# One tile for the high and low parts of a head's last 64 keys: attention and two gated blocks on one core

## The chip, the cores and the metric

The kernel runs on one core of one Trainium2 chip. The metric is the device time of one execution in microseconds (us), lower is better. Engines are named as in the profile: PE is TensorE, DVE is VectorE, ACT is ScalarE, POOL is GpSimd, SP is the engine whose queue issues all the DMAs here.

## The reference

Three stages follow each other. The change touches the first alone.

```python
# attention: q, k, v are (4, 8, 576, 64) = (batch, heads, seq, head_dim)
scores = scale * np.matmul(q, k.transpose(0, 1, 3, 2))
thresh = np.max(scores, axis=-1, keepdims=True) - tau
scores = np.where(scores >= thresh, scores, -1000000000.0)
scores = scores - np.max(scores, axis=-1, keepdims=True)
attn = np.exp(scores)
attn = attn / (np.sum(attn, axis=-1, keepdims=True) + 1e-09)
out = np.matmul(attn, v)
...
x = out as (2304, 512); x = (x @ w_a) * (x @ w_b) @ w_out       # d_ff 1536
h = x @ w_in; solu = h * softmax(h); out = layernorm(solu) * g_ln @ w_out   # d_ff 1024
```

## The kernel before

**Number format.** Everything that PE multiplies is split into a high part (the value copied into the type fp32r) and a low part (the value less its high part, again fp32r). A product of two such numbers is made of three matmuls: high with high, low with high, high with low.

**Attention by pairs of heads.** The 32 heads are worked in 16 pairs. A head has 576 keys, 4.5 tiles of 128, so a pair has 9 tiles of 128 keys (`SLOTS`), numbered s = 0 to 8. Tiles 0 to 3 are keys of the pair's first head, tiles 5 to 8 of its second, and tile 4 (`MID`) holds the last 64 keys of the first head in partitions 0 to 63 and the first 64 of the second in 64 to 127. For each tile the kernel does, in steps s = 0 to 8 of every pair:

- `scores` (PE, 4 matmuls, 8 for tile 4) for the tile s of the next pair, and `score_max` on DVE (L826): its row maxima. Both heads' maxima go over `high_max` (ACT), `low_max` (POOL, L537), `turn_max` (DVE, L834) and two DMAs into an operand of the next product.
- `scores_t` (PE, 4 or 8 matmuls) for tile s of this pair: scores with keys on partitions, less the maximum. It goes to one of two places in PSUM, so it waits until `mask` of tile s-2 is done.
- `exps` (ACT, L600): exp into `prob[:, s % 3]`. Because `prob` has 3 places, it waits until the low part of tile s-3 has been taken from the same place.
- `mask` (DVE, L840): zero where the score is under the threshold. It is issued one step later, behind `score_max` of that step.
- `high_probs` (ACT, L607): `p_hi`, one copy of 128x576. `low_probs` (POOL, L529): `p_lo = prob - p_hi`. Both in step s+1. Both have 6 places.
- `values` (PE, L1104): the products of v and the probabilities, with a column of ones so that the sums of the probabilities come out too. A head has t = 0 to 4 tiles, each with parts 0 (`v_hi` with `p_hi`), 1 (`v_lo` with `p_hi`) and 2 (`v_hi` with `p_lo`), each part two matmuls: 30 matmuls for a head. For tile 4 both heads make all three parts; the 64 rows of v that belong to the other head are zeros, in the array that the host lays out and in the column of ones.
- `copy_head` (ACT, L614): the finished head goes from PSUM (`o_ps`, one place for all heads) to `head_sb`. The first value product of the next head waits for it.

**Order.** Every engine's order is written out by hand. PE's products are dealt over the steps by three tables; a step's products stand behind its `scores` and `scores_t`:

```python
prev = [((1, 0), (1, 1), (1, 2), (2, 0)), ((2, 1), (2, 2), (3, 0), (3, 1)),
        ((3, 2), (4, 0), (4, 1), (4, 2))]
first = {3: ((0, 0), (0, 1), (0, 2), (1, 0)), 4: ((1, 1),), 5: ((1, 2), (2, 0), (2, 1), (2, 2)),
         6: ((3, 0), (3, 1), (3, 2)), 7: ((4, 0), (4, 1), (4, 2))}
second = {8: ((0, 0), (0, 1), (0, 2))}
```

`first` is the first head, `second` and then `prev` (steps 0 to 2 of the next pair) the second head. ACT calls in step 3 `copy_head` of the previous pair's second head and in step 8 that of the first head, both ahead of that step's `exps`; `high_probs(s-1)` stands behind `exps(s)`. POOL's order is: `low_max` in steps 0 and 5, `split_v` (`v_lo`, L521) in steps 1 and 6, and behind these `low_probs(s-1)`. DVE's order is `score_max(s)`, `mask(s-1)`, then `turn_max` in steps 0 and 5, `low_qk` (L817) in steps 2 and 7, `invert` in step 6.

`used_up(i, e, s, back)` is the count of `pv_done` at which the tile `back` places before s has been used by all its products.

Of the kernel before, what the change touches and what calls it, by code (L numbers as in the profile page):

```python
# [18 lines left out]
ALU = mybir.AluOpType  # L19
# [16 lines left out]
def build_program(nc, qkT, v_tiles, tau, w_a, w_b, w_o, w_in, w_out, g_col, eye, out):  # L36
# [35 lines left out]
    with outer:  # L72
# [209 lines left out]

            return (*pair_at(i, e + 1), s)

        def used_up(i, e, s, back):

            s -= back
            if s < 0:
                i, e, s = *pair_at(i, e - 1), s + SLOTS
            return (SLOTS + 1) * (2 * i + e) + (s + 1 if s < MID else s + 2)  # L290
# [208 lines left out]
        @block.gpsimd  # L499
        def _(pool):  # L500

            ones, side = slice(D, D + 1), slice(REST, P)
            jobs = [(qx[D:P, 0, :], 0.0), (qx[D:P, 1:ROLL, :], 0.0), (zeros[:, :], 0.0),
                    (ops[:, :, 0::2, S:WIDE], 0.0), (ops[:, :, 1::2, 0:REST], 0.0), (guard[:, :], 0.0),
                    (v_hi[:, :, :, ones], 1.0), (v_lo[:, :, :, ones], 0.0)]
            assert len(jobs) == CONSTS
            for n, (place, value) in enumerate(jobs):

                at_least(pool, consts_set, n)
                pool.memset(place.bitcast(F32), value).then_inc(consts_set, 1)  # L510
            pool.wait_ge(consts_set, CONSTS)

            pool.memset(guard[D:D + 1, :], 1e-9).then_inc(consts_set, 1)
            pool.memset(v_hi[REST:P, 0, MID, ones].bitcast(F32), 0.0).then_inc(consts_set, 1)
            pool.memset(v_hi[0:REST, 1, 0, ones].bitcast(F32), 0.0).then_inc(consts_set, 1)
            pool.wait_ge(consts_set, CONSTS + 3)

            def split_v(i, j):
                h = i * ROLL + j
                pool.wait_ge(v_hi_set, h + 1)  # L520
                pool.tensor_tensor(v_lo[:, j % 2, :, 0:D], v_raw[:, j % 2, :, :],  # L521
                                   v_hi[:, j % 2, :, 0:D].bitcast(F32), ALU.subtract).then_inc(v_lo_set, 1)

            def low_probs(i, e, s):
                n = number(i, e, s)
                r = (SLOTS * e + s) % RP
                pool.wait_ge(p_hi_done, n + 1)
                at_least(pool, pv_done, used_up(i, e, s, RP))
                pool.tensor_tensor(p_lo[:, r, :], prob[:, s % RAW, :], p_hi[:, r, :].bitcast(F32),  # L529
                                   ALU.subtract).then_inc(p_lo_done, 1)  # L530

            def low_max(i, j):
                h = i * ROLL + j
                pool.wait_ge(max_hi_done, h + 1)
                at_least(pool, max_turned, h)
                e, first = j // 2 % 2, MID * (j % 2)
                pool.tensor_tensor(max_cols[:, LOW:LOW + NT], neg_max[:, e, first:first + NT],  # L537
                                   max_cols[:, 0:NT].bitcast(F32), ALU.subtract).then_inc(max_split, 1)

            def step(i, e):  # L540
                for s in range(SLOTS):
                    ni, ne = pair_at(i, e + 1)
                    if s == 0:
                        low_max(i, 2 * e + 1)
                    if s == MID + 1 and exists(ni, ne):
                        low_max(ni, 2 * ne)
                    if s == 1:
                        split_v(i, 2 * e)
                    if s == 6:
                        split_v(i, 2 * e + 1)  # L550
                    if s > 0:
                        low_probs(i, e, s - 1)
                    elif not (isinstance(i, int) and 2 * i + e == 0):
                        low_probs(*pair_at(i, e - 1), SLOTS - 1)

            low_max(0, 0)
            for e in range(2):
                step(0, e)
            with pool.Fori(1, heads // ROLL - 1) as i:
                for e in range(2):  # L560
                    step(i, e)
            last = heads // ROLL - 1
            for e in range(2):
                step(last, e)
            low_probs(last, 1, SLOTS - 1)

            pool.wait_ge(y_done, NCH * NF)
            pool.memset(halfpow[:, :], -0.5).then_inc(half_set, 1)  # L568
            pool.wait_ge(half_set, 1)

            def rstd(i, j):
                n = i * 2 + j
                pool.wait_ge(var_done, n + 1)
                pool.tensor_tensor(small[:, 3:4], small[:, 2:3], halfpow[:, :], ALU.pow).then_inc(rstd_done, 1)

            with pool.Fori(0, NTT // 2) as i:
                for j in range(2):
                    rstd(i, j)
# [3 lines left out]
        def _(act):  # L582
# [13 lines left out]
            def exps(i, e, s):  # L596
                n, ps = number(i, e, s), st_ps[(SLOTS * e + s) % 2]
                act.wait_ge(st_done, n + 1)
                at_least(act, p_lo_done, n + 1 - RAW)
                act.activation(halves(prob[:, s % RAW, :]), ps[:, :, 0:HALF], ACT.Exp,  # L600
                               scale=SCALE).then_inc(exp_done, 1)

            def high_probs(i, e, s):
                n, r = number(i, e, s), (SLOTS * e + s) % RP
                act.wait_ge(mask_done, n + 1)
                at_least(act, pv_done, used_up(i, e, s, RP))
                act.activation(p_hi[:, r, :], prob[:, s % RAW, :], ACT.Copy).then_inc(p_hi_done, 1)  # L607

            def copy_head(i, j):
                h = i * ROLL + j  # L610
# [33 lines left out]
            def step(i, e):  # L644
                for s in range(SLOTS):
                    ni, ne = pair_at(i, e + 1)
                    if s == 3 and not (isinstance(i, int) and 2 * i + e == 0):
                        pi, pe = pair_at(i, e - 1)
                        copy_head(pi, 2 * pe + 1)
                    if s == 0:  # L650
                        high_max(i, 2 * e + 1)
                    if s == MID + 1 and exists(ni, ne):
                        high_max(ni, 2 * ne)
                    if s == SLOTS - 1:
                        copy_head(i, 2 * e)
                    exps(i, e, s)
                    if s > 0:
                        high_probs(i, e, s - 1)
                    elif not (isinstance(i, int) and 2 * i + e == 0):
                        high_probs(*pair_at(i, e - 1), SLOTS - 1)  # L660
                    if s == 0:
                        high_v(i, 2 * e)
                    if s == 5:
                        high_v(i, 2 * e + 1)
                    mi, me = pair_at(i, e + 2)
                    if s == 1 and exists(mi, me):
                        high_qk(mi, 2 * me)
                    if s == 6 and exists(mi, me):
                        high_qk(mi, 2 * me + 1)
                    if isinstance(i, int) and 2 * i + e == PAIRS - 1:  # L670
                        early(s)
# [6 lines left out]
            high_qk(0, 1)  # L678
            act.wait_ge(first_ops, FIRST_OPS)
            high_qk(0, 2)  # L680
            act.wait_ge(consts_set, CONSTS + 3)

            act.wait_ge(short_max, 1)
            act.activation(max_cols[:, 0:NT], neg_max[:, 0, 0:NT], ACT.Copy).then_inc(max_hi_done, 1)
# [373 lines left out]
        def _(pe):  # L1058
# [31 lines left out]
            def values(i, e, side, *parts):  # L1090

                for t, part in parts:
                    s = t + MID * side
                    n, r = number(i, e, s), (SLOTS * e + s) % RP
                    if (t, part) == (0, 0):
                        pe.wait_ge(v_lo_set, PAIR * (2 * i + e) + side + 1)
                        at_least(pe, head_out, PAIR * (2 * i + e) + side)
                    if part == 2:
                        pe.wait_ge(p_lo_done, n + 1)
                    elif part == 0:  # L1100
                        pe.wait_ge(p_hi_done, n + 1)
                    v, p = v_lo if part == 1 else v_hi, p_lo if part == 2 else p_hi
                    for b in range(2):
                        ins = pe.matmul(o_ps[0:D + 1, b, 0:HALF], v[:, side, t, :], p[:, r, b * HALF:(b + 1) * HALF],  # L1104
                                        start=(t == 0 and part == 0), stop=(t == NT - 1 and part == 2))
                    if part == 2:
                        ins.then_inc(pv_done, 1)

            def up(c, f, split=False, pieces=range(2 * NK)):
# [14 lines left out]
                if pieces[-1] == 2 * NK - 1:  # L1124
                    ins.then_inc(ab_done, 1)

            prev = [((1, 0), (1, 1), (1, 2), (2, 0)), ((2, 1), (2, 2), (3, 0), (3, 1)),
                    ((3, 2), (4, 0), (4, 1), (4, 2))]
            first = {3: ((0, 0), (0, 1), (0, 2), (1, 0)), 4: ((1, 1),), 5: ((1, 2), (2, 0), (2, 1), (2, 2)),
                     6: ((3, 0), (3, 1), (3, 2)), 7: ((4, 0), (4, 1), (4, 2))}  # L1130
            second = {8: ((0, 0), (0, 1), (0, 2))}

            def step(i, e):
                final = isinstance(i, int) and 2 * i + e == PAIRS - 1
# [193 lines left out]
```

## Time and profile before

| | us |
|---|---|
| median of 3 runs | 1016.99 (1016.47 to 1020.85) |
| the profiled execution | 1015.74 |
| its span, first to last instruction | 1013.6 |
| PE busy | 975.0 |
| DVE, ACT, POOL busy | 536.9, 415.4, 256.3 |

Attention fills about the first 345 us, the first gated block runs to about 806 us, the second to the end. The execution outside the span takes 2.1 us. The rows of the trace on which the prediction rests stand further down.

### The profile page before, as it was taken

The numbers are of one execution on the slowest core, as the hardware profiler recorded it, in microseconds if no ns is written. First come the engines' busy times: TensorE is split into PE (matmuls) and PEld (weight loads), VectorE is DVE, ScalarE is ACT, GpSimd is POOL, SyncE is SP. The second block draws the span as 40 slices with busy tenths as digits, with TensorE's granted clock in tenths as the row PEclk, the third lists the DMA queues.
The fourth block names the chain that finished last, engine by engine and source line by source line (L and its number), as shares of the span: only waits on it lengthen the run. The fifth ranks groups of instructions, "written<-read, shape, count | busy, mean of one in ns | idle before, by whom it ended". The sixth has DMA issues, their size and how long they took to land.

```text
span 1013.6 us, 16645 instructions
## 1 busy us (share of the span) xinstructions
PE 975.0 (96%) x5844; PEld 924.3 (91%) x5844; DVE 536.9 (53%) x863; ACT 415.4 (41%) x739; POOL 256.3 (25%) x242
## 2 busy tenths in 40 slices
PE   5999999999998999999999999999999999999997
PEld 4999999999997999999999999999999878888886
DVE  7787878777877654321321321221223676655664
ACT  3677767777776644211211211211212422223321
POOL 3777777777777400000000000000000000000000
PEclk9999999999999999999999999999999999999999
DMA  7566666666663343210010010000020200000000
GB/s 184 148 157 156 147 152 156 161 148 150 150 151 85 108 144 108 62 32 1 1 31 0 0 31 0 0 0 0 0 83 1 82 21 21 21 21 23 28 21 31
DMA packets 51566, 71.31 MB, mean 70 GB/s; under 512 B 14552, under 2 KB 24920, under 8 KB 51536
## 3 DMA queue, kind: packets, MB, share of 16 engines
q1 hardware_dynamic: 51536, 70.94, 27.0%
q8 instruction: 16, 0.26, 0.1%
q14 instruction: 14, 0.11, 0.0%
HBM read 33.25 MB, written 5.32 MB: 38 GB/s over the span
## 4 chain that ended last, share of the span: by engine, by line
PE 91%; issue 4%; DMA 1%; SPq 1%; DVE 1%; ACT 1%; POOL 0%; POOLq 0%; DVEq 0%; ACTq 0%
PE PS L1104 12%; PE PS L1121 10%; PE PS L1123 10%; PE PS L1122 10%; PE PS L1067 8%; PE PS L1069 8%; PE PS L1191 5%; PE PS L1189 5%; PE PS L1190 5%; PE PS L1248 3%; PE PS L1250 3%; PE PS L1249 3%; PE PS L1224 3%; PE PS L1222 3%; PE PS L1223 3%
## 5 line engine op out<-in xcount | busy, mean ns | idle before, releaser
L529 POOL TENSOR_TENSOR p_lo<-prob,p_hi 128x576 fp32r<-128x576 f32 x144 | 210.1, 1460 | 80.4 <-ACT p_hi L607 79.2
L1067 PE MATMUL PS<-ops 128*128 128x288 f32 x642 | 179.2, 301 | 15.9 <-DVE ops L902 6.8
L1121 PE MATMUL PS<-x_hi,w_ab_rolled 128*128 128x384 f32 x576 | 192.5, 334 | 1.6 <-issue 1.6
L1123 PE MATMUL PS<-x_hi,w_ab_rolled 128*128 128x384 f32 x576 | 192.4, 334 | 0.0
L1122 PE MATMUL PS<-x_lo,w_ab_rolled 128*128 128x384 f32 x576 | 192.4, 334 | 0.0
L1069 PE MATMUL PS<-ops 128*128 128x288 f32 x642 | 176.2, 296 | 0.0
L941 DVE TENSOR_TENSOR gate<-gate,PS 128x384 f32<-128x384 f32 x72 | 39.9, 554 | 253.5 <-ACT gate L707 253.5
L707 ACT ACTIVATE gate<-PS 128x384 f32<-128x384 f32 x72 | 35.4, 492 | 268.7 <-PE PS L1123 268.7
L1067 PEld LDWEIGHTS PS<-ops 128*128 128x128 f32 x642 | 121.4, 189 | 21.0 <-issue 8.1
L826 DVE TENSOR_REDUCE neg_max<-PS 128x1 f32<-128x576 f32 x144 | 107.6, 749 | 47.4 <-PE PS L1069 46.4
L1069 PEld LDWEIGHTS PS<-ops 128*128 128x128 f32 x642 | 121.6, 189 | 0.0
L607 ACT ACTIVATE p_hi<-prob 128x576 fp32r<-128x576 f32 x144 | 98.6, 684 | 51.1 <-DVE prob L840 42.2
L840 DVE SCALAR_TENSOR_TENSOR prob<-PS,neg_tau,prob 128x576 f32<-128x576 f32 x144 | 116.2, 807 | 2.7 <-ACT prob L600 2.7
L568 POOL MEMSET halfpow<- 128x1 f32 x1 | 0.1, 104 | 448.0 <-PE PS L1191 448.0
L1121 PEld LDWEIGHTS PS<-x_hi,w_ab_rolled 128*128 128x128 f32 x576 | 108.2, 188 | 1.8 <-issue 1.8
L1122 PEld LDWEIGHTS PS<-x_lo,w_ab_rolled 128*128 128x128 f32 x576 | 108.1, 188 | 0.0
L1123 PEld LDWEIGHTS PS<-x_hi,w_ab_rolled 128*128 128x128 f32 x576 | 108.1, 188 | 0.0
L600 ACT ACTIVATE prob<-PS 128x576 f32<-128x576 f32 x144 | 92.9, 645 | 35.5 <-PE PS L1069 30.9
L1189 PE MATMUL PS<-g_hi,w_od 128*128 128x384 f32 x288 | 96.2, 334 | 0.0
L1190 PE MATMUL PS<-g_lo,w_od 128*128 128x384 f32 x288 | 96.2, 334 | 0.0
L1191 PE MATMUL PS<-g_hi,w_od 128*128 128x384 f32 x288 | 96.2, 334 | 0.0
L1104 PE MATMUL PS<-p_hi,v_hi 128*65 128x288 f32 x320 | 68.8, 296 | 13.7 <-issue 13.6
(91 smaller groups left out, 1530.5 us busy)
## 6 DMA issues: line engine op xcount, KB each, us to landing
qk_raw<-qkT_dram SPq DMA_DIRECT2D x32, 288.0 KB, 3.1
ops<-qk_hi SPq DMA_DIRECT2D x62, 144.0 KB
ops<-qk_hi SPq DMA_DIRECT2D x31, 288.0 KB
ops<-qk_lo SPq DMA_DIRECT2D x62, 144.0 KB
v_raw<-v_tiles_dram SPq DMA_DIRECT2D x32, 160.0 KB, 2.5
xT<-head_sb SPq DMA_DIRECT2D x32, 144.0 KB, 3.2
out_dram<-o_sb SPq DMA_DIRECT2D x18, 256.0 KB, 2.0
stage<-inverse_dram SPq DMA_DIRECT2D x20, 192.0 KB, 3.9
```

What stands on the lines that cost most here:

```text
L529: pool.tensor_tensor(p_lo[:, r, :], prob[:, s % RAW, :], p_hi[:, r, :].bitcast(F32), ALU.subtract).then_inc(p_lo_done, 1)
L826: dve.tensor_reduce(out=neg_max[:, e, s:s + 1], in_=ps[:, :, 0:HALF], axis=AX_XY, op=ALU.max, negate=True).then_inc(max_done, 1)
L840: dve.scalar_tensor_tensor(out=p, in0=ps[:, :, 0:HALF], scalar=neg_tau[:, 0:1], in1=p, op0=ALU.is_ge, op1=ALU.mult).then_inc(mask_done, 1)
L1067: pe.matmul(ps[:, b, 0:HALF], weights[0][:, r, own], moving[0][:, r, cols], start=(n == 0), stop=False)
L1069: ins = pe.matmul(ps[:, b, 0:HALF], weights[1][:, r, own], moving[1][:, r, cols], start=False, stop=(n == len(parts) - 1))
L1104: ins = pe.matmul(o_ps[0:D + 1, b, 0:HALF], v[:, side, t, :], p[:, r, b * HALF:(b + 1) * HALF], start=(t == 0 and part == 0), stop=(t == N ...
L1121: pe.matmul(bank, w[:, 0, :], x_hi[:, k, :], start=(k == 0), stop=False)
L1122: pe.matmul(bank, w[:, 0, :], x_lo[:, k, :], start=False, stop=False)
L1123: ins = pe.matmul(bank, w[:, 1, :], x_hi[:, k, :], start=False, stop=(k == NK - 1))
L1189: pe.matmul(bank, w[:, 0, :], g_hi[:, f % 2, :], start=(f == 0), stop=False)
L1190: pe.matmul(bank, w[:, 0, :], g_lo[:, f % 2, :], start=False, stop=False)
L1191: ins = pe.matmul(bank, w[:, 1, :], g_hi[:, f % 2, :], start=False, stop=(f == NF - 1))
```

## The change

Tile 4 gets another layout. For the first head, place r of `p_hi` holds the high part of its 64 keys in partitions 0 to 63 and their low part in 64 to 127. For the second head, place r of `p_lo` holds the high part in partitions 64 to 127 and the low part in 0 to 63. The array of v repeats a head's 64 rows in both halves instead of zeros. So one product with `v_hi` takes in the high and the low part together, and one with `v_lo` is the second: two parts in place of three, for each of the two heads. The other tiles stay as they are. The two memsets of the ones column go.

What it takes: `high_probs(4)` is two copies of 64x576, one into each tensor. `low_probs(4)` is two subtractions of 64x576, each of which reads one half of the partitions and writes the other, with a wait on POOL's own count between them and behind them; the first starts when both copies are done. The counts of `p_hi` and `p_lo` rise by two for tile 4, and `parts_to` (the former `used_up`) is used for them as well.

The tables of PE's products are dealt anew, with `(4, 2)` and the second head's `(0, 2)` gone. On ACT `exps(s)` now comes first in a step; `copy_head` stands between `exps` and `high_probs`, in step 2 in place of 3 and in step 7 in place of 8.

```diff
@@ low_probs on POOL
-                n = number(i, e, s)
                 r = (SLOTS * e + s) % RP
-                pool.wait_ge(p_hi_done, n + 1)
-                at_least(pool, pv_done, used_up(i, e, s, RP))
-                pool.tensor_tensor(p_lo[:, r, :], prob[:, s % RAW, :], p_hi[:, r, :].bitcast(F32),
-                                   ALU.subtract).then_inc(p_lo_done, 1)
+                done = parts_to(i, e, s)
+                pool.wait_ge(p_hi_done, done)
+                at_least(pool, pv_done, parts_to(i, e, s, RP))
+                p, hi = prob[:, s % RAW, :], p_hi[:, r, :]
+                if s != MID:
+                    pool.tensor_tensor(p_lo[:, r, :], p, hi.bitcast(F32), ALU.subtract).then_inc(p_lo_done, 1)
+                else:
+                    a, b, other = slice(0, REST), slice(REST, P), p_lo[:, r, :]
+                    at_least(pool, p_lo_done, done - 2)
+                    pool.wait_ge(max_split, PAIR * (2 * i + e) + (3 if exists(*pair_at(i, e + 1)) else 2))
+                    pool.tensor_tensor(hi[b, :], p[a, :], hi[a, :].bitcast(F32), ALU.subtract).then_inc(p_lo_done, 1)
+                    pool.wait_ge(p_lo_done, done - 1)
+                    pool.tensor_tensor(other[a, :], p[b, :], other[b, :].bitcast(F32), ALU.subtract).then_inc(p_lo_done, 1)
+                    pool.wait_ge(p_lo_done, done)
@@ exps and high_probs on ACT
-                at_least(act, p_lo_done, n + 1 - RAW)
+                at_least(act, p_lo_done, parts_to(i, e, s, RAW))
...
-                act.activation(p_hi[:, r, :], prob[:, s % RAW, :], ACT.Copy).then_inc(p_hi_done, 1)
+                p = prob[:, s % RAW, :]
+                if s != MID:
+                    act.activation(p_hi[:, r, :], p, ACT.Copy).then_inc(p_hi_done, 1)
+                else:
+                    for part, n in ((p_hi, 0), (p_lo, REST)):
+                        own = slice(n, n + REST)
+                        act.activation(part[own, r, :], p[own, :], ACT.Copy).then_inc(p_hi_done, 1)
@@ step on ACT
-                    if s == 3 and not (isinstance(i, int) and 2 * i + e == 0):
-                        pi, pe = pair_at(i, e - 1)
-                        copy_head(pi, 2 * pe + 1)
...
-                    if s == SLOTS - 1:
+                    exps(i, e, s)
+
+                    if s == 2 and not (isinstance(i, int) and 2 * i + e == 0):
+                        pi, pe = pair_at(i, e - 1)
+                        copy_head(pi, 2 * pe + 1)
+                    if s == SLOTS - 2:
                         copy_head(i, 2 * e)
-                    exps(i, e, s)
@@ values on PE
-                    if part == 2:
-                        pe.wait_ge(p_lo_done, n + 1)
+                    v, p = v_lo if part == 1 else v_hi, p_lo if part == 2 else p_hi
+                    last = 1 if s == MID else 2
+                    if s == MID:
+                        p = p_lo if side else p_hi
+                        pe.wait_ge(p_lo_done, parts_to(i, e, s) - 1 + side)
+                    elif part == 2:
+                        pe.wait_ge(p_lo_done, parts_to(i, e, s))
@@ the tables
-            prev = [((1, 0), (1, 1), (1, 2), (2, 0)), ((2, 1), (2, 2), (3, 0), (3, 1)),
-                    ((3, 2), (4, 0), (4, 1), (4, 2))]
+            prev = [((1, 1), (1, 2), (2, 0), (2, 1)), ((2, 2), (3, 0), (3, 1), (3, 2)), ((4, 0), (4, 1), (4, 2))]
...
-                     6: ((3, 0), (3, 1), (3, 2)), 7: ((4, 0), (4, 1), (4, 2))}
-            second = {8: ((0, 0), (0, 1), (0, 2))}
+                     6: ((3, 0), (3, 1), (3, 2)), 7: ((4, 0), (4, 1))}
+            second = {8: ((0, 0), (0, 1), (1, 0))}
@@ v on the host
-            vt = np.zeros((B * H // 2, 2, full + P, D), np.float32)
-            vt[:, 0, :S] = vp[:, 0]
-            vt[:, 1, full + P - S:] = vp[:, 1]
+            ends = [list(range(S)) + list(range(full, S)), list(range(S - full)) + list(range(S))]
+            vt = np.stack([vp[:, n, rows] for n, rows in enumerate(ends)], axis=1)
```

## Rows read from the trace of the kernel before

**Rows 1.** The page: busy time of each engine, share of the span, instructions.

```profile
PE 975.0 (96%) x5844; PEld 924.3 (91%) x5844; DVE 536.9 (53%) x863; ACT 415.4 (41%) x739; POOL 256.3 (25%) x242
```

**Rows 2.** Busy time in a stretch (start:end, length, PE, PEld, DVE, ACT, POOL, clock, DMA).

```profile
28.80:288.10 259.30, 248.07 (x1825) 240.90 (x1824) 205.42 (x299) 191.44 (x338) 194.25 (x170) 1.00 0.64 152
```

**Rows 3.** Waits of PE, 46 to 286 us (total, times, longest).

```profile
PE PS L1104 <- issue: 10.8, 25, 0.5
```

**Rows 4.** Timeline of PE, one pair (start, duration; idle before in brackets).

```profile
205.82 0.45 PE L1104 MATMUL PS<-p_hi,v_hi 128*65 128x288 f32 x2 [0.41 <-issue]
...
216.98 0.45 PE L1104 MATMUL PS<-p_hi,v_hi 128*65 128x288 f32 x2 [0.48 <-issue]
...
218.33 0.30 PE L1067 MATMUL PS<-ops 128*128 128x288 f32 x1
...
222.55 0.32 PE L1067 MATMUL PS<-ops 128*128 128x288 f32 x1
...
225.76 0.45 PE L1104 MATMUL PS<-p_hi,v_hi 128*65 128x288 f32 x2 [0.39 <-issue]
```

**Rows 5.** Chain that ended last: value products back to back (start, duration).

```profile
31.36 1.06 PE PS L1104 x8
```

**Rows 6.** Timeline of ACT, the same pair.

```profile
211.61 0.69 ACT L607 ACTIVATE p_hi<-prob 128x576 fp32r<-128x576 f32 x1 [0.42 <-PE PS L1104]
...
215.01 0.63 ACT L600 ACTIVATE prob<-PS 128x576 f32<-128x576 f32 x1
...
216.16 0.72 ACT L614 ACTIVATE head_sb<-PS,guard 65x576 f32<-65x576 f32 x1
...
222.53 0.69 ACT L607 ACTIVATE p_hi<-prob 128x576 fp32r<-128x576 f32 x1 [0.63 <-DVE prob L840]
...
224.94 0.72 ACT L614 ACTIVATE head_sb<-PS,guard 65x576 f32<-65x576 f32 x1
```

**Rows 7.** Timeline of POOL, the same pair.

```profile
212.45 1.44 POOL L529 TENSOR_TENSOR p_lo<-prob,p_hi 128x576 fp32r<-128x576 f32 x1 [0.26 <-ACT p_hi L607]
213.84 0.80 POOL L521 TENSOR_TENSOR v_lo<-v_raw,v_hi 128x320 fp32r<-128x320 f32 x1
214.69 1.44 POOL L529 TENSOR_TENSOR p_lo<-prob,p_hi 128x576 fp32r<-128x576 f32 x1
216.43 1.60 POOL L529 TENSOR_TENSOR p_lo<-prob,p_hi 128x576 fp32r<-128x576 f32 x1 [0.30 <-ACT p_hi L607]
219.09 1.43 POOL L529 TENSOR_TENSOR p_lo<-prob,p_hi 128x576 fp32r<-128x576 f32 x1 [1.07 <-ACT p_hi L607]
220.48 0.20 POOL L537 TENSOR_TENSOR max_cols<-neg_max,max_cols 128x5 fp32r<-128x5 f32 x1
```

**Rows 8.** Timeline of DVE, the same pair.

```profile
212.23 0.21 DVE L834 STREAM_TRANSPOSE max_turn<-max_cols 128x32 f32<-128x32 f32 x1 [0.73 <-POOL max_cols L537]
...
215.38 1.37 DVE L817 TENSOR_TENSOR qk_lo<-qk_raw,qk_hi 128x576 fp32r<-128x576 f32 x1
...
217.33 0.81 DVE L840 SCALAR_TENSOR_TENSOR prob<-PS,neg_tau,prob 128x576 f32<-128x576 f32 x1
...
220.82 0.21 DVE L834 STREAM_TRANSPOSE max_turn<-max_cols 128x32 f32<-128x32 f32 x1 [0.81 <-POOL max_cols L537]
...
221.61 0.81 DVE L840 SCALAR_TENSOR_TENSOR prob<-PS,neg_tau,prob 128x576 f32<-128x576 f32 x1
```

**Rows 9.** Groups of POOL by shape: a low part, and memsets.

```profile
L529 POOL TENSOR_TENSOR p_lo<-prob,p_hi 128x576 fp32r<-128x576 f32 x144 | 210.1, 1460 | 80.4 <-ACT p_hi L607 79.2
...
L510 POOL MEMSET ops<- 64x1920 f32 x1 | 1.7, 1698 | 0.1
L510 POOL MEMSET ops<- 128x512 f32 x2 | 1.1, 528 | 0.1
```

**Rows 10.** Timeline of ACT in the prologue: a copy of 64 partitions.

```profile
4.50 0.68 ACT L675 ACTIVATE ops<-qk_hi 64x576 fp32r<-64x576 f32 x1
```

**Rows 11.** One line of DVE: shortest, median and longest (ns).

```profile
L817 DVE TENSOR_TENSOR qk_lo<-qk_raw,qk_hi x31: 748/1244/1369, 7.1 to 295.2; 128x576 fp32r<-128x576 f32 x31
```

More of the change, by code:

```diff
@@ L283, in early_tile, with parts_to @@
             return (*pair_at(i, e + 1), s)
-        def used_up(i, e, s, back):
+        def parts_to(i, e, s, back=0):
             s -= back
@@ L500, in _ @@
         def _(pool):
-            ones, side = slice(D, D + 1), slice(REST, P)
+            ones = slice(D, D + 1)
             jobs = [(qx[D:P, 0, :], 0.0), (qx[D:P, 1:ROLL, :], 0.0), (zeros[:, :], 0.0),
@@ L513, in _ @@
             pool.memset(guard[D:D + 1, :], 1e-9).then_inc(consts_set, 1)
-            pool.memset(v_hi[REST:P, 0, MID, ones].bitcast(F32), 0.0).then_inc(consts_set, 1)
-            pool.memset(v_hi[0:REST, 1, 0, ones].bitcast(F32), 0.0).then_inc(consts_set, 1)
-            pool.wait_ge(consts_set, CONSTS + 3)
+            pool.wait_ge(consts_set, CONSTS + 1)
             def split_v(i, j):
@@ L605, in high_probs @@
                 act.wait_ge(mask_done, n + 1)
-                at_least(act, pv_done, used_up(i, e, s, RP))
-                act.activation(p_hi[:, r, :], prob[:, s % RAW, :], ACT.Copy).then_inc(p_hi_done, 1)
+                at_least(act, pv_done, parts_to(i, e, s, RP))
+                p = prob[:, s % RAW, :]
[5 more added lines that the diff above has]
+                        act.activation(part[own, r, :], p[own, :], ACT.Copy).then_inc(p_hi_done, 1)
             def copy_head(i, j):
@@ L680, in _ @@
             high_qk(0, 2)
-            act.wait_ge(consts_set, CONSTS + 3)
+            act.wait_ge(consts_set, CONSTS + 1)
             act.wait_ge(short_max, 1)
@@ L1093, in values @@
                     s = t + MID * side
-                    n, r = number(i, e, s), (SLOTS * e + s) % RP
+                    r = (SLOTS * e + s) % RP
                     if (t, part) == (0, 0):
@@ L1097, in values @@
                         at_least(pe, head_out, PAIR * (2 * i + e) + side)
-                    if part == 2:
-                        pe.wait_ge(p_lo_done, n + 1)
+                    v, p = v_lo if part == 1 else v_hi, p_lo if part == 2 else p_hi
[5 more added lines that the diff above has]
+                        pe.wait_ge(p_lo_done, parts_to(i, e, s))
                     elif part == 0:
-                        pe.wait_ge(p_hi_done, n + 1)
-                    v, p = v_lo if part == 1 else v_hi, p_lo if part == 2 else p_hi
+                        pe.wait_ge(p_hi_done, parts_to(i, e, s))
                     for b in range(2):
                         ins = pe.matmul(o_ps[0:D + 1, b, 0:HALF], v[:, side, t, :], p[:, r, b * HALF:(b + 1) * HALF],
-                                        start=(t == 0 and part == 0), stop=(t == NT - 1 and part == 2))
-                    if part == 2:
+                                        start=(t == 0 and part == 0), stop=(t == NT - 1 and part == last))
+                    if part == last:
                         ins.then_inc(pv_done, 1)
```

## The prediction

> **What bounds the kernel now.** I read the page first: PE is busy 975.0 us, no other engine over 537 [rows 1]. The change touches attention alone, so I asked for the busy times of a stretch of 13 alike pairs: of 259.3 us PE has 248.1, DVE 205.4, POOL 194.3, ACT 191.4 [rows 2]. PE is the bound, but no engine is far off: POOL has 5.0 us left in each pair of 19.94 us (205.82 to 225.76 [rows 4]), ACT 5.2, DVE 4.1. Next the waits of PE: one kind, 25 times, 10.8 us together [rows 3]; the timeline shows what it is, the first value product of a head, 0.48 us in step 8 and 0.39 in step 3 [rows 4]. It waits for `copy_head`: that begins at 216.16, takes 0.72 and ends at 216.88, the product starts at 216.98; the other ends at 225.66, the product starts at 225.76 [rows 6]. So a pair has about 0.9 us that a better order could give back.
>
> Then I read the other engines in the order of their queues, since each wait there stands in front of all behind it. DVE shows the second limit: `turn_max` waits at 212.23 and 220.82 for POOL's `low_max`, and from 212.23 to the end of `mask(7)` at 218.14 DVE has no pause [rows 8]. PE's `scores_t(0)` of the next pair needs that mask and starts at 218.33; its `scores_t(2)` needs `mask(0)`, which ends at 222.42, and starts at 222.55 [rows 4, 8]. Behind PE's two visible gaps there is thus a DVE chain with 0.13 to 0.19 us to spare, and in front of that chain stands POOL.
>
> **The change part by part.**
>
> *Products.* Four matmuls go per pair. Eight take 1.06 us back to back, 0.1325 each [rows 5]: 0.53 us per pair, 8.5 for 16 pairs, if PE is what each pair waits for.
>
> *High part of tile 4 on ACT.* Two copies of 64 partitions for one of 128. A copy of 64x576 took 0.68 us [rows 10] against 0.69 for 128x576 [rows 6], so partitions are not what is paid for: the second copy starts about 0.59 after the first (the spacing of copies that follow each other) and costs ACT that 0.59. They run at 211.61 and 212.20, the second ends at 212.88. ACT has 5.2 us free, and `exps(6)` behind them moves by 0.6 without DVE noticing, whose queue is full there. Cost on the path through ACT: nothing. But POOL starts its low parts only behind both: before, 0.15 us after the copy (212.30 to 212.45 [rows 6, 7]), now at 213.03.
>
> *Low part of tile 4 on POOL.* Two subtractions of 64x576 where one of 128x576 took 1.44 [rows 7] (mean 1.46 [rows 9]). The trace has none on 64 partitions. The nearest rows are memsets: 1920 columns on 64 partitions took 1698 ns, 512 columns on 128 took 528, 0.88 and 1.03 ns a column [rows 9]. Time goes by columns; half the partitions save nothing. Bounds for the half: 0.72 (if partitions did count) to 1.60 (the longest low part in this pair); I take 1.44. The wait for its own count between them I put at 0.06. So: 213.03 to 214.47, 214.53 to 215.97. POOL's extra work is 1.5 us per pair out of 5.0 free, but not where it is free.
>
> *Who waits for that.* First, `exps(7)`: it reuses the place of tile 4 in `prob`, and began at 215.01 with `p_lo(4)` done at 213.89 [rows 6, 7], 1.1 us to spare. Now it begins at 216.05. `copy_head` stands directly behind it: 0.58 later, 216.63 to 217.35, and PE's product of the second head starts at 217.45, 0.47 later than before [rows 4], although PE came 0.26 earlier (two matmuls fewer in step 7). This half of the pair loses. `mask(7)` would start at 217.33 anyway and is not moved; `p_lo` of tile 4 is there for PE in time.
>
> Second, POOL's queue. Before, it paused 0.30 and 1.07 us between `p_lo(4)` and `low_max` [rows 7]; it started 0.58 late and has 1.5 more, so it is now late itself. From 215.97 without a pause: `v_lo` 0.85 (213.84 to 214.69), then tiles 5, 6 and 7 at 1.40 to 1.45 with about 0.1 for `exps(8)`, which waits for tile 5: `low_max` at 221.15 in place of 220.48. `turn_max` and `score_max(1)` follow, `mask(0)` ends at 223.07 (before 222.42), `scores_t(2)` starts at 223.12 (before 222.55), `p_hi(0)` at 223.17 (before 222.53 [rows 6]).
>
> *The head copied earlier.* Here the new order pays. Behind `p_hi(0)` come `qk_hi` and `exps(2)`, 0.58 each, and now `copy_head`, without `p_hi(1)` in front of it. It starts at 224.93 (before 224.94), PE's first product at 225.75 (before 225.76). From there all is as before, so a pair takes 19.93 us against 19.94: the four products and the better order are just used up by POOL's lateness. DVE's part of step 3 and the moved `p_hi(1)` have their users over 1 us later and cost nothing.
>
> *One price is still open: the port.* `low_qk` took 0.75 us at its shortest and 1.37 here [rows 8, 11]: it was issued at 215.38 while `p_lo(5)` ran, and ended 0.62 after that did (216.13); the low part that began during it took 1.60 instead of 1.44 [rows 7]. The two get in each other's way. After the change `low_qk` still comes at 215.38, and POOL's `v_lo` is issued just as `p_lo(4)` ends at 215.97, with `low_qk` already in line. What POOL loses lies between 0 (it slips in first) and 0.62 (it stands until `low_qk` is done). Every bit goes down the chain above to PE. I take the middle, 0.3.
>
> The Trainium skill (SBUF — State Buffer, section "SBUF: two separate sides") says of this pair of engines that the port is an exclusive lock and the one that comes second is blocked for the whole instruction. By that rule it would be the full 0.62 in each pair.
>
> *The rest.* The two memsets of the prologue and the array of v (same size) cost or save nothing. In the last pair PE has four products fewer (0.5 us) and POOL up to 1.5 us more shortly before the end; I put that at zero, within 0.7 either way. The gated blocks are untouched.
>
> *Sum.* About 14 pairs show the pattern. 14 x (0.30 - 0.01) = +4.1 us on the profiled 1015.74: 1019.8. The median of the runs lies 1.25 us above the profiled execution: 1021.
>
> **Rivals.**
>
> *As meant: faster.* If POOL's halves were cheap, the gaps would go until DVE's chain binds. In the first half `scores_t(0)` can't start before 218.19 (`mask(7)`), 0.14 gained; in the second the gap with its lag behind the copy (about 0.5) and two matmuls (0.26) go. That is 0.88 per pair, 12 us: 1005. For it: the gaps are real. Against it: the halves would have to take about 0.8 us each. The bound of 0.5% (5 us, about what runs of this kernel can tell from no change) needs a pair 0.36 shorter, so 0.65 less from POOL: halves of 1.11 us, or of 1.27 if the port costs nothing. 27 in 100, since a half was never measured.
>
> *POOL late, port cheap: no change.* The middle case with a port price of 0 to 0.35 gives 1017 to 1022. Together with mixed cases 33 in 100. That the change does nothing at all isn't possible: 64 matmuls go.
>
> *Slower than forecast.* A full block of 0.62: 14 x 0.61 = 8.5, 1025.5. If the halves, which write other partitions than they read, cost 1.60 each, another 0.3 per pair: 1030. It decides as soon as POOL loses over 0.37 per pair. Slower by over 0.5%, all cases: 40 in 100.
>
> **How the numbers follow.** The likeliest case is that POOL's chain sets the pair; its own range is 1016 to 1026 (chance 0.55). Eight in ten needs part of the faster case: 1006 to 1029. Faster 0.27, same 0.33, slower 0.40. The forecast of 1021 lies just inside "same".
>
> **What would show it.** (1) POOL's rows in 64x576: 1.44 us or not. (2) `exps(7)` with idle time ended by POOL's low part, about 1 us a pair. (3) PE's gap in step 8 longer than 0.48, the one in step 3 shorter than 0.39 but with waits for `mask(0)` before it. (4) POOL without pause from the halves to `low_max`, and DVE idle at the second `turn_max` well over 0.81. (5) `v_lo` after the halves longer than 0.80 by what the port costs. (6) Pairs of about 20.2 us. The forecast is wrong if (1) comes in near 1 us, or if PE finds its heads copied in step 8.

## The result: slower, and by more than forecast

| | median, us | runs |
|---|---|---|
| before | 1016.73 | 1015.15 to 1020.85 |
| changed | 1039.84 | 1039.31 to 1041.38 |
| ratio | 1.0223 | 95% interval 1.0191 to 1.0256 |

The forecast was 1021, in a range up to 1029. The change costs 23 us, of which the forecast had four. The page of the changed kernel (busy time by engine; granted clock in forty slices):

```profile
PE 982.4 (95%) x5780; PEld 924.3 (89%) x5780; DVE 534.6 (51%) x863; ACT 424.0 (41%) x755; POOL 280.3 (27%) x256
...
PEclk9999999999998999999999999999999999999999
```

The 64 products are gone (5844 before [rows 1]), POOL is busy 24 us longer, and the clock has a dent. The last `copy_head` starts at 369.73 us instead of 344.36, 25.4 us later, and the span is 26.0 us longer (1039.6 against 1013.6): all but 0.6 us was lost in attention. The profiled execution of the changed kernel is the longest of its four (1041.38), so these parts add up to somewhat more than the 23 us of the medians.

**Where PE waits now**, 46 to 290 us (waiting engine and line, what it waited for; total, times, longest), beside the single kind of [rows 3]:

```profile
PE PS L1125 <- ACT head_sb L629: 12.0, 10, 1.3
...
ACT prob L608 <- POOL p_lo L537: 11.0, 11, 1.2
...
PE PS L1083 <- DMA ops<-max_dram: 7.7, 11, 0.8
```

Two waits in each pair, one of them for a DMA that was nowhere in the waits of before. One pair, PE:

```profile
208.06 0.47 PE L1125 MATMUL PS<-p_lo,v_hi 128*65 128x288 f32 x2 [1.18 <-ACT head_sb L629]
...
210.30 0.40 PE L1083 MATMUL PS<-ops 128*128 128x288 f32 x1 [0.71 <-DMA ops<-max_dram]
```

The first is in step 8 (0.48 before [rows 4]), the second in front of `scores_t(0)` of the next pair. The wait of step 3 (0.39 before [rows 4]) is gone. POOL, then ACT, of the same pair:

```profile
203.58 1.43 POOL L535 TENSOR_TENSOR p_hi<-prob,p_hi 64x576 fp32r<-64x576 f32 x1 [0.97 <-ACT p_lo L622]
205.09 1.42 POOL L537 TENSOR_TENSOR p_lo<-prob,p_lo 64x576 fp32r<-64x576 f32 x1
206.59 1.19 POOL L519 TENSOR_TENSOR v_lo<-v_raw,v_hi 128x320 fp32r<-128x320 f32 x1
207.75 4.18 POOL L529 TENSOR_TENSOR p_lo<-prob,p_hi 128x576 fp32r<-128x576 f32 x3
```

```profile
201.88 0.69 ACT L622 ACTIVATE p_hi<-prob 64x576 fp32r<-64x576 f32 x1 [0.25 <-DVE prob L856]
202.59 0.68 ACT L622 ACTIVATE p_lo<-prob 64x576 fp32r<-64x576 f32 x1
...
206.55 0.65 ACT L608 ACTIVATE prob<-PS 128x576 f32<-128x576 f32 x1 [1.03 <-POOL p_lo L537]
207.09 0.73 ACT L629 ACTIVATE head_sb<-PS,guard 65x576 f32<-65x576 f32 x1
```

The first chain reads off here: the second half tile ends at 206.51, `exps(7)` starts at 206.55 after 1.03 us idle, `copy_head` behind it ends at 207.82, PE goes on at 208.06. `v_lo` ends at 207.78, at the same moment. The second chain needs SP's rows:

```profile
207.97 0.35 SPq L319 DMA_DIRECT2D v_raw<-v_tiles_dram  x1
208.42 0.26 SPq L361 DMA_DIRECT2D ops<-max_dram  x1
```

`load_v` (L319) refills the place of v that `split_v` has to be done with. It is issued 0.19 us after `v_lo` ends at 207.78, and `load_max` (L361), which brings the maxima of the next pair, stands behind it in SP's queue. It lands when PE goes on at 210.30, 1.88 us later. The chain of work that ended last names the same links further down (start, duration; `SPq L319` is the issue of `load_v`):

```profile
309.65 1.43 POOL p_hi L535
...
311.16 1.43 POOL p_lo L537
...
312.66 1.20 POOL v_lo L519
...
313.88 0.34 SPq L319
...
314.26 1.78 DMA ops<-max_dram
...
316.08 0.40 PE PS L1083
```

**The clock.** In five places the granted clock is 0.5, the level of 1.2 GHz, in stretches of 3.4 and 6.8 us; in the profiled execution of before it is 1.00 throughout attention. Two of them lie among the regular pairs. Busy time in two stretches of 2 us (length, PE, PEld, DVE, ACT, POOL, clock, DMA):

```profile
188.00:190.00 2.00, 2.00 (x9) 1.94 (x10) 0.67 (x2) 0.78 (x2) 1.43 (x2) 0.50 0.71 214
...
192.00:194.00 2.00, 2.00 (x18) 2.00 (x16) 1.36 (x3) 1.40 (x3) 0.80 (x2) 1.00 1.00 206
```

9 matmuls against 18 in 2 us. It fell right after the two pauses of a pair: PE had waited 1.19 us before its start at 185.4 and 0.80 before that at 187.7. The other dip, at 273.0, follows pauses of 1.18 and 0.75. The other 11 regular pairs have such pauses too (1.1 to 1.3 and 0.5 to 0.8 us) and no dip, so the pauses alone don't say when the clock falls.

**The loss in parts of the profiled execution** (25.6 us together), read from the distances of the `copy_head` of first heads in ACT's timeline (before: 19.8 to 20.0):

| where | added, us |
|---|---|
| first head copied (38.75, before 36.94) | 1.8 |
| the next 13 pairs: 20.4 to 21.2 each, without the dips | 12.1 |
| two dips among them (pairs of 22.6 where 20.95 was usual) | 3.3 |
| the pair of the next head (27.69, before 21.19) | 6.5 |
| the last pair (22.46, before 20.61) | 1.9 |

The 6.5 us has its place in SP too. There it loads the inverses for the first block, and behind them the operands of a later pair. SP's own waits, 295 to 345 us:

```profile
SPq L319 <- POOL v_lo L519: 7.5, 2, 4.5
...
SPq L388 <- DMA inverse_dram<-inverse: 2.4, 1, 2.4
```

The second of these, absent before, follows from the first, since the store of the inverses stands behind `load_v` as well. PE then waits 4.59 us for `ops<-qk_lo` (1.14 before), and the clock falls for 6.8 us. In the last pair it falls once more, for 3.4 us at 348.1, after pauses of 0.75 and 2.23 us.

### The profile page after: what moved, and what is told of

Same layout as the page of the kernel before. It is cut to its first block, busy times and chain, and to the rows that moved or that the text cites. A ratio compares the mean times of both kernels' runs of the same rounds, so it can differ in the third digit from the quotient of the medians.

```text
span 1039.6 us, 16677 instructions
## 1 busy us (share of the span) xinstructions
PE 982.4 (95%) x5780; PEld 924.3 (89%) x5780; DVE 534.6 (51%) x863; ACT 424.0 (41%) x755; POOL 280.3 (27%) x256
## 4 chain that ended last, share of the span: by engine, by line
PE 75%; POOL 8%; issue 7%; DMA 4%; DVE 3%; ACT 2%; SPq 1%; POOLq 0%; ACTq 0%; DVEq 0%
PE PS L1143 9%; PE PS L1144 9%; PE PS L1142 9%; PE PS L1125 5%; PE PS L1209 5%; PE PS L1211 5%; PE PS L1210 5%; PE PS L1083 5%; PE PS L1085 4%; PE PS L1268 3%; PE PS L1270 3%; PE PS L1269 3%; PE PS L1244 3%; PE PS L1242 3%; PE PS L1243 3%
## 5 line engine op out<-in xcount | busy, mean ns | idle before, releaser
L1083 PE MATMUL PS<-ops 128*128 128x288 f32 x642 | 185.9, 310 | 30.1 <-DMA ops<-max_dram 10.0
L529 POOL TENSOR_TENSOR p_lo<-prob,p_hi 128x576 fp32r<-128x576 f32 x128 | 183.0, 1438 | 63.0 <-ACT p_hi L617 62.6
L1085 PE MATMUL PS<-ops 128*128 128x288 f32 x642 | 180.6, 301 | 0.0
L1083 PEld LDWEIGHTS PS<-ops 128*128 128x128 f32 x642 | 124.9, 195 | 39.2 <-issue 24.3
L1085 PEld LDWEIGHTS PS<-ops 128*128 128x128 f32 x642 | 125.2, 195 | 0.0
L617 ACT ACTIVATE p_hi<-prob 128x576 fp32r<-128x576 f32 x128 | 86.8, 678 | 15.8 <-DVE prob L856 14.2
L1125 PE MATMUL PS<-p_lo,v_hi 128*65 128x288 f32 x288 | 63.2, 301 | 17.8 <-ACT head_sb L629 14.4
```

Source lines behind the costliest of these rows:

```text
L529: pool.tensor_tensor(p_lo[:, r, :], p, hi.bitcast(F32), ALU.subtract).then_inc(p_lo_done, 1)
L1083: pe.matmul(ps[:, b, 0:HALF], weights[0][:, r, own], moving[0][:, r, cols], start=(n == 0), stop=False)
L1085: ins = pe.matmul(ps[:, b, 0:HALF], weights[1][:, r, own], moving[1][:, r, cols], start=False, stop=(n == len(parts) - 1))
```

## The experiments

Each ratio is against runs of the kernel before on the same chip.

| run | what | median, us | ratio | 95% |
|---|---|---|---|---|
| e1 | before + ACT's new order | 1010.33 | 0.9919 | 0.9892 to 0.9946 |
| e2 | changed, load_max ahead of load_v | 1030.90 | 1.0121 | 1.0091 to 1.0152 |
| e3 | changed, half tiles of 288 columns | 1010.70 | 0.9918 | 0.9892 to 0.9944 |
| e4 | changed, v split first | 1020.77 | 1.0027 | 1.0012 to 1.0042 |
| e5 | changed, ACT's old order | 1048.20 | 1.0293 | 1.0276 to 1.0311 |
| e6 | e1 + one more half tile on POOL | 1028.69 | 1.0103 | 1.0087 to 1.0120 |
| e7 | e4 + copy_head ahead of exps(7) | 1015.03 | 0.9966 | 0.9952 to 0.9979 |
| e8 | e1 + low_qk one step later | 1023.23 | 1.0056 | 1.0040 to 1.0073 |
| e9 | changed, copy_head ahead of exps(7) | 1040.10 | 1.0197 | 1.0167 to 1.0226 |
| e10 | e7, half tiles of 288 columns | 1014.92 | 0.9964 | 0.9945 to 0.9982 |
| e11 | e1 + v split first | 1010.23 | 0.9914 | 0.9886 to 0.9942 |

### Order alone (e1) and layout alone (e5)

e1 is the kernel before with this edit:

```diff
-                    if s == 3 and not (isinstance(i, int) and 2 * i + e == 0):
-                        pi, pe = pair_at(i, e - 1)
-                        copy_head(pi, 2 * pe + 1)
...
-                    if s == SLOTS - 1:
-                        copy_head(i, 2 * e)
                     exps(i, e, s)
+                    if s == 2 and not (isinstance(i, int) and 2 * i + e == 0):
+                        pi, pe = pair_at(i, e - 1)
+                        copy_head(pi, 2 * pe + 1)
+                    if s == SLOTS - 2:
+                        copy_head(i, 2 * e)
```

> The kernel before with only ACT's new order (exps first in a step, copy_head behind it in steps 2 and 7); tile 4 keeps its three products. Theory (the loss of the change comes from POOL's two half tiles, the order itself pays): PE's wait for a head in step 3 (0.55 us between starts) goes, that in step 8 shrinks until DVE's chain binds (0.14 us gained), so a pair takes about 19.3 us in place of 19.94 and the time is 1007 to 1010. Rival (the order is what hurts, because copy_head now stands ahead of high_probs and behind exps): pairs over 20 us, time above 1020.

1010.33 us, pairs of 19.2 to 19.6. By the last regular pair 7.1 us are gained (`copy_head` at 297.57, before 304.69); the last two pairs give 1.8 of them back, and the time is 0.3 us over what was expected. In those two pairs the granted clock is 0.50 for 3.4 us, at 317.6, after a pause of 2.65 us; in the trace of before it is 1.00 there. Both of PE's waits for a head are gone; the one kind that is listed from 46 to 290 us is small and DVE's:

```profile
PE PS L1067 <- DVE neg_max L826: 1.2, 6, 0.2
```

PE is now busy almost throughout (46 to 286 us; same columns as [rows 2]):

```profile
46.00:286.00 240.00, 237.90 (x1739) 229.86 (x1738) 195.32 (x285) 181.65 (x323) 181.76 (x161) 1.00 0.65 156
```

e5 is the opposite: the changed kernel with the old order put back on ACT.

> The changed kernel with ACT's order as before: copy_head ahead of exps in steps 3 and 8; the layout of tile 4, the half tiles and the tables of the change stay. Theory (the half tiles hold exps(7), and in step 8 copy_head stands behind exps(7) and high_probs(6)): PE's wait in step 8 grows from 1.35 to about 1.9 us, the wait in step 3 (0.5) is back, so pairs of 21.5 us or more and a time of 1045 to 1060. Rival (layout and order were bad only together): under 1035.

1048.2 us, pairs of 21.2 to 21.9, and three of 23.0 to 23.5 with a dip of the clock, each right after a pause of 1.8 us. The order of the change gains 7 us without the layout and 8 us with it; the layout (with its half tiles and PE's new tables) costs 30 us in either order. PE's waits in e5:

```profile
PE PS L1124 <- ACT head_sb L629: 25.2, 20, 1.8
...
PE PS L1082 <- DMA ops<-max_dram: 1.1, 5, 0.2
```

The wait for the head has grown to 1.8 us as expected. The one for the maxima has shrunk to 0.2. The likely reason is that PE comes later and the load runs on meanwhile: one wait covers part of another.

### POOL's time: taken away (e3), added (e6)

e3, the changed kernel; the low part of tile 4 is left out for columns 288 to 575:

```diff
-pool.tensor_tensor(hi[b, :], p[a, :], hi[a, :].bitcast(F32), ALU.subtract)
+pool.tensor_tensor(hi[b, 0:HALF], p[a, 0:HALF], hi[a, 0:HALF].bitcast(F32), ALU.subtract)
...
-pool.tensor_tensor(other[a, :], p[b, :], other[b, :].bitcast(F32), ALU.subtract)
+pool.tensor_tensor(other[a, 0:HALF], p[b, 0:HALF], other[b, 0:HALF].bitcast(F32), ALU.subtract)
```

> The changed kernel with POOL's two half tiles cut to the first 288 of 576 columns; the low part of tile 4 is left out for the other columns (two memsets in the prologue fill them once). Theory (the time of these two subtractions is the cause): each takes about 0.76 us in place of 1.43, POOL is 1.35 us earlier at exps(7) and at v_lo, both of PE's waits nearly go (0 to 0.3 us left each), pairs about 19.2 to 19.4 us, time 1005 to 1012. Rival (waits, order and ACT's second copy are the cause): pairs stay above 20.3 us, time above 1028.

1010.70 us, pairs of 18.9 to 19.5. The half tiles take 0.81 us (line, engine, operation, shapes, count; busy, mean ns), and PE's waits fall to about 0.2 us each:

```profile
L539 POOL TENSOR_TENSOR p_lo<-prob,p_lo 64x288 fp32r<-64x288 f32 x13 | 10.5, 808 | 1.0
```

```profile
PE PS L1127 <- ACT head_sb L631: 1.9, 10, 0.2
PE PS L1085 <- DMA ops<-max_dram: 1.8, 8, 0.3
```

e6, on top of e1, with all three products kept:

```diff
+                if s == MID:
+                    pool.wait_ge(p_lo_done, n + 1)
+                    pool.tensor_tensor(scratch[0:REST, :], prob[0:REST, s % RAW, :], p_hi[0:REST, r, :].bitcast(F32),
+                                       ALU.subtract).then_inc(extra_done, 1)
+                    pool.wait_ge(extra_done, 2 * i + e + 1)
```

> The kernel before with ACT's new order (1010.3) and one more subtraction of 64x576 on POOL behind the low part of tile 4, into a tile that nobody reads; exps(7) waits for it as it does for the second half tile in the change, POOL waits for it too. All three products stay. Theory (the length of POOL's work there is the whole cause): it takes 1.43 us, pairs grow from 19.4 to 20.0 to 20.6, with waits of PE for head_sb and for ops<-max_dram, time 1020 to 1032. Rival (the layout hurts through something else, as the split counts or the writes into other partitions): 1010 to 1014.

1028.69 us: 18 us over e1 for one subtraction of 1.43 us, and the waits for it, in each of 16 pairs, 23 us of POOL time in all, on an engine that has 5 us free in each pair. It writes the partitions that it reads, and there is no new layout; POOL's time alone does it, and PE waits in the same two places. In the first of them the theory expected the head to come last; it is `v_lo`:

```profile
L535 POOL TENSOR_TENSOR scratch<-prob,p_hi 64x576 f32<-64x576 f32 x12 | 17.1, 1426 | 0.9
```

```profile
PE PS L1076 <- DMA ops<-max_dram: 9.8, 11, 1.0
PE PS L1113 <- POOL v_lo L523: 4.0, 11, 0.4
```

The theory called the length of POOL's work the whole cause. e6 shows 18 of the 30 us that the layout costs. The other 11, and what the four products should have saved, lie with what e6 does not have: the second copy on ACT, for which POOL stands idle 0.97 us in the changed kernel, the other waits of the half tiles, and the dips of the clock (3.3 us in the profiled execution). No run takes these apart.

### The two chains: e2, e9, e4, e7

e2 swaps two lines of SP's `step`:

```diff
-                head(load_v, i, e + 1, 1)
                 head(load_max, i, e + 1, 0)
+                head(load_v, i, e + 1, 1)
```

> The changed kernel with two lines of SP's queue swapped: load_max of the next pair's first head ahead of load_v. Theory (the second wait of PE, 0.9 us in each pair for ops<-max_dram, comes from SP standing at load_v until POOL has made v_lo behind the two half tiles): that wait goes, pairs shrink from 20.9 to 20.0 to 20.3, with shorter pauses of PE there are fewer dips of the granted clock, time 1022 to 1030. Rival (the maxima themselves come late, from POOL's low_max over DVE's turn_max): the wait stays, time 1039.

1030.90 us, 9 us less, 0.9 us over what was expected. The wait for the maxima is gone, pairs take 20.0 to 20.6, and there is no dip among the regular pairs. Left are:

```profile
PE PS L1125 <- ACT head_sb L629: 13.3, 11, 1.3
PE PS L1125 <- POOL v_lo L519: 1.1, 1, 1.1
```

e9 takes the other chain: in step 7 `copy_head(i, 2 * e)` stands ahead of `exps(i, e, s)`.

> The changed kernel with copy_head ahead of exps(7) on ACT as its only edit. Theory (two chains hang on the half tiles, and v_lo is behind both): PE's wait of 1.35 us for head_sb is replaced by one for v_lo of about 1.0 to 1.2 us, the wait for ops<-max_dram stays at about 0.9, pairs 20.6 to 20.9, time 1033 to 1039. Rival (the head's late copy is the main cause of the change's loss): pairs under 20.2, time under 1026.

1040.10 us, against 1039.84 unchanged, and 1 us over what was expected; pairs of 20.4 to 21.2, and two of 22.7 with a dip of the clock. The head is there in time, and PE stands in the same place for v, which POOL makes behind the half tiles:

```profile
PE PS L1124 <- POOL v_lo L519: 11.5, 11, 1.1
PE PS L1082 <- DMA ops<-max_dram: 9.2, 11, 0.9
```

One wait mended shows the next that ends at nearly the same moment. e4 splits v of the second head first:

```diff
-                    if s == 6:
+                    if s == 5:
                         split_v(i, 2 * e + 1)
```

with `high_v` ahead of `high_probs(4)` on ACT, and a wait for `v_lo` in front of the half tiles.

> The changed kernel with v of the second head split one step earlier: high_v ahead of high_probs(4) on ACT, split_v ahead of the two half tiles on POOL. The work is the same, only what stands behind the half tiles changes. Theory (two chains hang on the half tiles: exps(7) and copy_head; v_lo, load_v and load_max): the second wait (0.9 us for ops<-max_dram) goes, the first grows from 1.35 us by 0.5 to 0.9, since the half tiles end later; pairs 20.5 to 21.0, time 1034 to 1042. Rival (only v_lo matters): first wait unchanged, pairs 20.0, time 1025.

1020.77 us: better than the theory said, 19 us for a move that takes no work away. The theory had the first wait grow by 0.5 to 0.9, since the half tiles would end later. It stayed at 1.2 us, and the pairs take 20.05 us on average, so the rival's picture (first wait unchanged, pairs of 20.0) is the one that came:

```profile
PE PS L1126 <- ACT head_sb L630: 13.2, 11, 1.3
```

`v_lo` fits into the time in which POOL had waited for ACT's copies (0.97 us in the changed kernel), takes 0.82 instead of 1.19, and the half tiles start hardly later. The last but one pair falls to 21.85 us (27.69 in the changed kernel), and SP's waits there no longer list `v_lo`.

e7 has both, v first and the copy first.

> The kernel of the run with v split first (1020.8), and in step 7 copy_head ahead of exps(7) on ACT, so that the head no longer waits for the half tiles. Theory: the wait for head_sb goes (1.35 us a pair); in its place PE waits 0.5 to 0.9 us for the second half tile itself, which its first product of the second head reads; pairs 19.3 to 19.8, time 1008 to 1014. Rival (exps(7) itself, through mask(7), binds as soon as the head is there): pairs 20.0, time 1019 to 1022.

1015.03 us, 1 us over what was expected, pairs of 19.3 to 19.9, and hardly a wait listed for PE: one of 0.3 us. The wait of 0.5 to 0.9 us for the second half tile, which the theory expected, is not there. Pauses of 0.1 to 0.24 us are left in front of `scores` and of `values`, too small for the list. It beats the kernel before by 0.3%, but not the order alone.

### What the four products are worth: e10, and what DVE allows: e8, e11

e10 is e7 with the half tiles of e3 (low part of tile 4 left out for half of the columns).

> The kernel with v split first and copy_head ahead of exps(7) (1015.0), and POOL's half tiles cut to 288 of 576 columns (low part of tile 4 left out for the rest, filled once by two memsets). Theory (with the waits mended PE is still held 0.2 to 0.3 us here and there by DVE's queue, as in the run of the order alone, but has four products fewer): pairs 18.9 to 19.2, time 1004 to 1008, the first version under the order alone. Rival (DVE's chain binds all: the four products give nothing even when POOL's work is cheap): pairs 19.3 to 19.4, time 1009 to 1012.

1014.92 us, the time of e7: cheap POOL work gives nothing once v and the head come first. The theory (1004 to 1008) failed. The rival is right in that, but its sizes are off too (19.7 us a pair and not 19.35), and PE now waits for DVE:

```profile
PE PS L1085 <- DVE neg_max L844: 8.7, 12, 0.9
```

Set beside e3, which has the same half tiles and the same products but neither v nor the head first, e10 is 4 us slower (19.67 against 19.27 us a pair). So with cheap POOL work the two moves cost time. e11 below shows none of it for v first, in a kernel with three products; `copy_head` ahead of `exps(7)` by itself was tried only in the changed kernel (e9).

What the four products are worth is read better from e3 against e1: pairs of 19.27 against 19.37 us, 0.10 of the 0.53 us that they take, and the same time (1010.70 and 1010.33). So something else than PE's products sets e3's pairs. PE's listed waits there are short (0.2 to 0.3 us, for `head_sb` and for `ops<-max_dram`); that DVE's chain is behind them is a reading that no run shows.

e8 tried to relieve DVE in e1 by moving `low_qk` from steps 2 and 7 to 3 and 8.

> The kernel before with ACT's new order (1010.3), and DVE's low_qk moved from steps 2 and 7 to steps 3 and 8. Theory (with the heads in time DVE binds, by score_max(8) and score_max(3) standing behind low_qk, 0.3 us a pair): the waits of PE for neg_max go, pairs 19.0 to 19.2, time 1005 to 1008. Rival (the next user of low_qk's place in the queue, mask or the DMAs of the operands, comes late instead): 1010 or more.

1023.23 us, 15 us over what the theory expected. The rival was right: SP deals the operands only when `low_qk` is done.

```profile
PE PS L1067 <- DMA ops<-qk_lo: 8.1, 13, 1.1
PE PS L1067 <- DVE neg_max L826: 1.8, 6, 0.3
```

e11 is e1 with v split first.

> The kernel before with ACT's new order (1010.3) and v of the second head split one step earlier, as in the run with v split first. Theory (in that kernel POOL has slack and DVE binds, so v_lo and load_max are in time already): 1009 to 1012, no change. Rival (low_max on POOL moves earlier behind it and relieves DVE): 1004 to 1008; or p_hi(4) and p_lo(4) come late behind it: 1013 or more.

1010.23 us, no change against e1's 1010.33. Where POOL has slack, its order costs nothing. Its profiled execution (1008.6) has the clock at 1.00 throughout attention and keeps the whole gain: last `copy_head` at 337.22, 7.1 us before that of the kernel before. The kernel before, run beside the experiments, took 1015.9 to 1017.0 us where the mean granted clock was 1.000, and 1017.1 to 1021.5 where it was lower.

## Why the prediction was wrong

**Right, with their sizes.** (One slip in the sums: the parts of the gain under "As meant" add up to 0.90 a pair, not 0.88.) The half tiles: 1.44 forecast, 1.43 measured, so half the partitions cost the same time. The wait between them: 0.06 forecast, they start 1.51 apart. `exps(7)` held about 1 us: 1.03. The wait in step 8 longer: 0.48 to 1.18. The wait in step 3 was to be shorter than 0.39, with waits for `mask(0)` ahead of it; it is gone, and so are those. `turn_max` waiting well over 0.81: 1.01. The port: 0.3 was taken between 0 and 0.62; `v_lo` behind the half tiles took 1.19 us where it took 0.80 [rows 7], 0.39. Here DVE's rows bear the reading out:

```profile
205.79 1.34 DVE L833 TENSOR_TENSOR qk_lo<-qk_raw,qk_hi 128x576 fp32r<-128x576 f32 x1
```

It ended at 207.13, 0.62 after the half tile, as it had before, and `v_lo`, issued at 206.59, ended 0.65 after that. By the rule of the Trainium skill (SBUF — State Buffer, "SBUF: two separate sides") the second of the two stands until the first is done; this case agrees with it within the 0.15 us that `v_lo` needs less than its full time from there.

**The start of the half tiles** was put too early. The second copy on ACT starts 0.71 after the first and not 0.59, and POOL begins 0.31 behind its end and not 0.15: 1.70 us after the first copy in place of 1.42, a small term.

**The step that failed** is "Second, POOL's queue". It followed what POOL's lateness does to `low_max`, `turn_max` and `mask(0)`, and said of `v_lo` only that it takes 0.85 us. Who waits for `v_lo` was not asked. Two do: PE's first product of the second head (e9 shows it), and SP at `load_v`, with `load_max` and the store of the inverses behind it. The chain from the end of `v_lo` to PE takes 0.19 + 0.45 + 1.88 = 2.52 us. In the kernel before `v_lo` ended at 214.64 and `scores_t(0)` came at 218.33, so about 1.2 us was to spare; the half tiles used more than that. With the forecast's own times `v_lo` ends at 215.97 + 0.85 + 0.30 = 217.12, and 2.52 later is 219.64, 0.84 behind the 218.80 at which `scores_t(0)` was then due (218.33 and the 0.47 of the late head). Measured: 0.71. The sentence "From there all is as before, so a pair takes 19.93 us" left this wait out. The path that the step did follow held PE nowhere in the pair shown. `turn_max` came late, but `score_max(1)` behind it then waited for PE:

```profile
212.12 0.21 DVE L850 STREAM_TRANSPOSE max_turn<-max_cols 128x32 f32<-128x32 f32 x1 [1.01 <-POOL max_cols L545]
212.72 0.76 DVE L842 TENSOR_REDUCE neg_max<-PS 128x1 f32<-128x576 f32 x1 [0.39 <-PE PS L1085]
```

In place of that path the runs show 0.5 to 0.8 us of waiting for the maxima in each pair (0.70 on average), two dips of the clock, and the 6.5 us at the loading of the inverses, where SP is behind in the same way. A second term failed with it, "The rest": the end of attention was put at zero, within 0.7 either way, and took 6.5 us in the pair with the inverses and 1.9 in the last.

How much hangs on it is shown by e4: with v out of the way the kernel takes 1020.77 us, pairs of 20.05 where 20.23 was forecast. The total of the other terms came out nearly as worked, but not each of them: in e4 `v_lo` pays nothing at the port (0.79 to 0.82 us; the next low part pays, 1.66 in place of 1.43), and in the pair at 200 us PE runs without a listed pause from its product at 199.23 to the next late head at 219.19, where the forecast had `mask(0)` hold it. So the agreement of 1020.77 with 1021 is partly luck.

**The rivals.** "As meant" had the right condition but the wrong worth: with half tiles of 0.81 us it gave 1005, measured 1010.7 (e3). The pairs stop at about 19.3 us, and e1 gets there with the three products, PE busy 237.90 of 240 us. "Slower than forecast" named the port and the partitions written, and both stayed within their bounds (0.39 and 1.43 us); its 1030 wasn't enough because the wait for `ops<-max_dram` was not among its mechanisms.

**Not settled.** That the pauses of PE bring the dips of the clock fits the traces but was not tried by itself. There are two or three dips among the 13 regular pairs of the changed kernel, e5 and e9, where every pair has two long pauses (1.2 and up to 0.8 us, 1.8 and 0.8, 1.0 and 0.9), and none in e1 to e4, e6, e7, e8, e10 and e11; most pairs with such pauses have no dip either. What e6 leaves of the layout's cost, and what holds e3 at 19.27 us a pair, are open. Why e10's DVE wait is as long as 0.9 us was not tried either; in its trace one `low_qk` takes 1.73 us.

## What to carry to other kernels

A queue that gets more work has to be followed to everyone behind it, also behind small instructions that look free: list every semaphore that the delayed instructions raise and who waits on it, the DMA queue's waits first, since what stands behind a held DMA issue is held too. An engine with 25% of its time free can cost nearly its whole added time if the work lands ahead of something that others need; the same work behind a reordered `split_v` cost 19 us less. When two edits come together, try each alone: here the order gains 0.8% and is the best complete version found (1010 us; e11 is no different), and of the saving of products, for which the layout was made, only a fifth showed in the pairs even with the half tiles cut to half of their columns (e3).

## What the hardware showed

- POOL's subtraction costs by columns: 1.43 us for 64x576 with the output in the other 64 partitions, 1.43 for 64x576 with the output in the same partitions (e6), 1.43 to 1.44 for 128x576, 0.81 for 64x288 (e3).
- In the changed kernel the granted clock fell from 2.4 to 1.2 GHz for 3.4 us in 2 of 13 pairs, both times after two pauses of PE of 1.2 and 0.8 us close behind each other, which cost a pair 1.65 us; with the 1.2 us pause alone in each pair (e2, e4) it did not. In e5 it fell in 3 of 13, each time right after a pause of 1.8 us, with the pair's other pause (0.7 to 0.8 us) some 10 us away.
- A wait in SP's queue holds the loads behind it: with `load_max` ahead of `load_v` (e2) PE's wait of 0.5 to 0.8 us for `ops<-max_dram` is gone.
